# Causal attention and two feed-forward networks on one core: attention steps rebuilt, 512-token tiles, and part of the value product computed between the attention steps

## The edit

The kernel is written anew around the same computation. Lines and names below are cut from the diff; the parts left out are the loads, the semaphores and the cutting of weights.

- The networks run over five tiles of 512, 512, 512, 512 and 256 tokens instead of six of 384.
- In attention, q and k are turned together in five transposes and cut afterwards; the causal mask is added to the decay by GpSimd instead of by a matmul; the first query tile has 64 rows, not the last; both products with V of a head stand in one place of the step.
- The value products of three of the five tiles are computed in steps 10 to 33 of attention, as six groups of three matmuls a step, in two lumps of three groups; ScalarE copies each finished unit, which is stored to DRAM and loaded back when the gate of that unit is there.

```diff
-    T = 384
-    NT = TOK // T
+    T = 512
+    TILES = [(i * T, min(T, TOK - i * T)) for i in range((TOK + T - 1) // T)]
+    EARLY_TILES = 3
+    ORDER1 = [2, 0, 1, 4, 3]
+    GROUPS = 6
+    VAL_STEP = 10
...
+            def products(h):
+                pe.wait_ge(s_vlo, h + 1)
...
+                pe.wait_ge(s_ptlo, TURNS * h + TURNS)
...
+            def early(s, i):
+                g = group_at(s, i)
+                if g is None:
+                    return
+                n, tile, j, kk = early_unit(g)
+                if kk == 0:
+                    need(pe, s_ve, n - 1)
+                    if tile == 0:
+                        pe.wait_ge(s_wlo, j + 1)
+                if j == 0:
+                    pe.wait_ge(s_xlo, NK * tile + kk + 1)
+                last = up(ps[:, n % 2, :], wv[:, j], tile, kk)
+                if kk == NK - 1:
+                    last.then_inc(s_early, 1)
...
+            for s in range(STEPS):
+                turned, scored, more = 1 <= s <= NH, s < NH, s + 1 < NH
+                if scored:
+                    scores(s, 4)
+                for i in range(3):
+                    early(s, i)
+                if s >= 2:
+                    products(s - 2)
+                if turned:
+                    turn(s - 1, 1)
+                if scored:
+                    scores(s, 3)
+                if more:
+                    qk_turn(s + 1)
+                if turned:
+                    turn(s - 1, 2)
+                for i in range(3, 6):
+                    early(s, i)
+                if scored:
+                    scores(s, 2)
+                if turned:
+                    turn(s - 1, 3)
+                if scored:
+                    scores(s, 1)
+                    scores(s, 0)
+                if turned:
+                    turn(s - 1, 4)
...
+            def output(h):
+                act.wait_ge(s_pv, h + 1)
...
+            for s in range(STEPS):
...
+                if scored:
+                    exps(s, 4)
+                early(s, 0)
+                if s >= 2:
+                    output(s - 2)
+                early(s, 1)
+                if turned:
+                    pt_hi(s - 1, 1)
+                if scored:
+                    exps(s, 3)
+                early(s, 2)
+                if more:
+                    qk_hi(s + 1, 0)
+                    qk_hi(s + 1, 1)
+                if turned:
+                    pt_hi(s - 1, 2)
...
+                early(s, 3)
+                if scored:
+                    exps(s, 2)
+                if turned:
+                    pt_hi(s - 1, 3)
+                early(s, 4)
+                if scored:
+                    exps(s, 1)
+                    exps(s, 0)
+                early(s, 5)
+                if turned:
+                    pt_hi(s - 1, 4)
...
+            def gate(ti, j):
+                n = U1 * ti + j
...
+                for kk in range(NK):
+                    last = up(ps[:, n % 2, 0:tile_of(visit)[1]], gate_w(j), visit, kk)
+                last.then_inc(s_gate, 1)
+                if n >= N_EARLY:
+                    for kk in range(NK):
+                        last = up(ps[:, 2 + n % 2, 0:tile_of(visit)[1]], wv[:, j], visit, kk)
+                    last.then_inc(s_val, 1)
```

More of the change, by code:

```diff
@@ L178, in within_one, with at @@
-        def within_one(h):
-            return not isinstance(h, int) or h > 0
+        with ExitStack() as attention:
+            def at(name, shape, dt):
+                return attention.enter_context(nc.sbuf_tensor(name, shape, dt))
+            raw = at("raw", [P, 3, QT, 2, D], F32)
+            rawv = at("rawv", [P, 3, QT, D], F32)
+            q2 = at("q2", [P, 2, S], F32R)
+            k2 = at("k2", [P, 2, 2, S], F32R)
+            v2 = at("v2", [P, 3, QT, P], F32R)
+            probs = at("probs", [P, 2, PCOL[QT]], F32)
+            pt = at("pt", [P, 2 * PT_N], F32R)
+            decay = at("decay", [P, 2, S], F32)
+            xo = at("xo", [P, 2, S], F32)
@@ L244, in fused_kernel @@
         block = ctx.enter_context(nc.Block())
[L250 to L266, removed]
@@ L271, in at_hand @@
[L271 to L293, removed]
@@ new lines, in out_w, with slot2, part_slot @@
+        def out_w(j):
+            return go_slot(2 * j + 1)
+        def slot2(m):
+            return (gate_w, lambda j: wv[:, j], out_w)[m % 3](m // 3)
+        def part_slot(c):
+            if c < C_GO:
+                return wv[:, c]
+            if c < C_2:
+                return go_slot(c - C_GO)
+            return slot2(c - C_2)
+        CUT_STEP = {4 + j: [j] for j in range(U1)}
+        CUT_STEP.update({18 + i: [C_GO + i] for i in range(EARLY_GO)})
+        CUT_FIRST = [C_GO + EARLY_GO, C_GO + EARLY_GO + 1]
@@ new lines, in released, with early_unit, group_at @@
+        def released(eng, m):
+            j, last = m // 3, U1 * (len(ORDER1) - 1)
+            if m % 3 == 0:
+                eng.wait_ge(s_gate, last + j + 1)
+            elif m % 3 == 1:
+                eng.wait_ge(s_val, U1 + j + 1)
+            else:
+                eng.wait_ge(s_down, last + j + 1)
+        def early_unit(g):
+            n, kk = divmod(g, NK)
+            return n, n // U1, n % U1, kk
+        def group_at(s, i):
+            g = GROUPS * (s - VAL_STEP) + i
+            return g if VAL_STEP <= s and 0 <= g < NK * N_EARLY else None
@@ new lines, in store_x, with x_stored, store_early @@
+            def store_x(h):
+                b, hh = divmod(h, H)
+                sp.wait_ge(s_o, h + 1)
+                for a in range(2):
+                    sp.dma_start(x_d[a, hh // 2, hh % 2 * D:hh % 2 * D + D, b * S:(b + 1) * S],
+                                 xo[a * D:(a + 1) * D, h % 2, :]).then_inc(s_xst[h % 2], 16)
+            def x_stored(heads):
+                for i in range(2):
+                    need(sp, s_xst[i], 32 * len(range(i, heads, 2)))
+            def store_early(n):
+                tile, j = divmod(n, U1)
+                sp.wait_ge(s_ve, n + 1)
+                sp.dma_start(h_d[j, :, tile * T:(tile + 1) * T], gval[:, n % 2, :]).then_inc(s_vst[n % 2], 16)
@@ L485, in _ @@
[L485 to L503 removed]
+            load_decay(0)
+            load_decay(1)
+            load_v(1)
@@ new lines, in _ @@
+            parts = sorted(c for cs_ in CUT_STEP.values() for c in cs_)
+            for s in range(STEPS):
+                if 1 <= s and s + 1 < NH:
+                    sp.wait_ge(s_max, QT * s)
+                    load_decay(s + 1)
+                if s + 2 < NH:
+                    if s >= 1:
+                        sp.wait_ge(s_vlo, s)
+                        sp.wait_ge(s_qt, s)
+                    load_qk(s + 2)
+                    load_v(s + 2)
+                if s >= 2:
+                    store_x(s - 2)
+                if s + 1 < NH:
+                    double_k(s + 1)
+                for c in CUT_STEP.get(s + 1, []):
+                    load_part(c)
+                for i in range(GROUPS):
+                    g = group_at(s, i - 2)
+                    if g is not None and g % NK == NK - 1:
+                        store_early(early_unit(g)[0])
+                for visit, kk in ([X_END[s]] if s in X_END else []) + ([X_MID[s + 1]] if s + 1 in X_MID else []):
+                    x_stored(min(NH, H * VISITS[visit] + 2 * kk + 2 if visit < EARLY_TILES else H))
+                    load_x(visit, kk)
@@ new lines, in _, with loads_for @@
+            for n in range(N_EARLY - 1, N_EARLY):
+                store_early(n)
+            def loads_for(parts_):
+                for c in parts_:
+                    load_part(c)
+            x_stored(NH)
+            for i in range(2):
+                sp.wait_ge(s_vst[i], 16 * N_EARLY // 2)
+            loads_for(CUT_FIRST)
+            load_early(0)
+            load_early(1)
+            for ti in range(len(ORDER1)):
+                for j in range(U1):
+                    n = U1 * ti + j
+                    if n + 2 < N_EARLY:
+                        load_early(n + 2)
+                    if ti == 0:
+                        loads_for(CUT_GO[j])
+                    if ti == len(ORDER1) - 1:
+                        loads_for(CUT_2[j])
+                    visit = FIRST1 + ti + 1
+                    if 1 <= j <= NK and visit > 3:
+                        if visit < FIRST2:
+                            load_x(visit, j - 1)
+                        else:
+                            load_y(visit, j - 1)
+                    if j == 1 and ti > 0:
+                        store_y(ti - 1)
@@ new lines, in _ @@
+            store_y(len(ORDER1) - 1)
+            for tj in range(len(ORDER2)):
+                for u in range(U2):
+                    if tj == 0:
+                        loads_for(CUT_REST.get(u, []))
+                    if 1 <= u <= NK and tj + 1 < len(ORDER2):
+                        load_y(FIRST2 + tj + 1, u - 1)
+                    if u == 1 and tj > 0:
+                        store_out(tj - 1)
```

(211 more changed lines are left out.)

1227 lines of the change are left out of this document (448 added, 779 removed).

## The program it belongs to

```python
def _attn_ref(q, k, v, f):                 # 4 batches, 8 heads, 576 positions, 64 per head
    scores = scale * np.matmul(q, k.transpose(0, 1, 3, 2))
    cum = np.cumsum(np.log(np.clip(f, 0.0001, 1.0)), axis=-1)
    decay = cum[:, :, :, None] - cum[:, :, None, :]
    scores = np.where(causal, -1000000000.0, scores + decay)
    attn = np.exp(scores - np.max(scores, axis=-1, keepdims=True))
    attn = attn / (np.sum(attn, axis=-1, keepdims=True) + 1e-09)
    return np.matmul(attn, v)

x = attention, laid out as 2304 tokens x 512
gate = 1.0 / (1.0 + np.exp(-(x @ w_gate)))         # 512 x 1536
x = gate * (x @ w_val) @ w_out                     # 512 x 1536, 1536 x 512
h = x @ w_in                                       # 512 x 2048
out = np.where(h > 0.0, h, np.exp(np.minimum(h, 0.0)) - 1.0) @ w_out2   # 2048 x 512
```

## Baseline

| | before |
|---|---|
| time, median of 3 | 1118.34 us |
| span of the profiled execution | 1115.9 us |
| PE busy, matmuls | 1099.6 us, 99%, 6560 |
| DVE busy | 541.4 us, 49% |
| ACT busy | 428.3 us, 38% |
| POOL busy | 215.9 us, 19% |
| chain that ended last | PE 97% |
| chain by line | L1133, L1134, L1135 (three-matmul products) 20%, 19%, 19%; L1205 (last product) 18%; L1060 (probabilities by V) 6%; L1044 (turns) 5% |

### One profiled run, no edit

The page is one execution under the profiler, slowest core; times in us unless marked ns, Lnnn a source line. Parts: engine busy times, 40 slices in busy tenths (PEclk is TensorE's granted clock), DMA queues, the critical chain, the costliest instruction groups (busy, mean ns, idle before and its releaser), DMA issues.

```text
span 1115.9 us, 18776 instructions
## 1 busy us (share of the span) xinstructions
PE 1099.6 (99%) x6560; PEld 1029.4 (92%) x6560; DVE 541.4 (49%) x1312; ACT 428.3 (38%) x1087; POOL 215.9 (19%) x361
## 2 busy tenths in 40 slices
PE   6999999999999999999999999999999999999998
PEld 5888888889999999999999999999999999999997
DVE  7888888896852212122122256553433334343333
ACT  5999999983212212112122121232323223232222
POOL 6677777784001001001010000000000000000000
PEclk9999999999999999999999999999999999999999
DMA  6455555566432002020020034300101010010000
GB/s 157 123 142 135 130 138 136 140 178 188 127 95 85 1 10 76 1 87 1 1 85 1 1 113 132 115 19 1 57 1 57 1 41 16 0 56 0 29 1 29
DMA packets 107741, 75.46 MB, mean 68 GB/s; under 512 B 60768, under 2 KB 93536, under 8 KB 107680
## 3 DMA queue, kind: packets, MB, share of 16 engines
q1 hardware_dynamic: 107680, 74.62, 23.6%
HBM read 55.65 MB, written 18.95 MB: 67 GB/s over the span
## 4 chain that ended last, share of the span: by engine, by line
PE 97%; DVE 1%; SPq 1%; issue 1%; ACT 0%; DMA 0%; POOL 0%; DVEq 0%
PE ps L1133 20%; PE ps L1135 19%; PE ps L1134 19%; PE ps L1205 18%; PE ps L1060 6%; PE ps L1044 5%; PE ps L998 3%; PE ps L1019 2%; PE ps L1020 2%; PE ps L1001 1%; PE ps L1021 1%; PE ps L1027 1%; PE ps L1028 1%; SPq L326 0%; PE ps L1029 0%
## 5 line engine op out<-in xcount | busy, mean ns | idle before, releaser
L1205 PE MATMUL ps<-weights,hid 128*128 128x512 f32 x864 | 213.5, 391 | 0.7 <-DVE hid L767 0.7
L1205 PEld LDWEIGHTS ps<-weights,hid 128*128 128x128 f32 x864 | 160.7, 188 | 28.9 <-DVE hid L767 1.1
L1133 PE MATMUL ps<-acts_odd,weights 128*128 128x384 f32 x480 | 161.6, 337 | 0.8 <-issue 0.8
L1134 PE MATMUL ps<-acts_odd,weights 128*128 128x384 f32 x480 | 161.5, 336 | 0.0
L1133 PE MATMUL ps<-acts,weights 128*128 128x384 f32 x480 | 161.0, 335 | 0.4 <-DVE acts L767 0.4
L1135 PE MATMUL ps<-acts_odd,weights 128*128 128x384 f32 x480 | 161.4, 336 | 0.0
L1135 PE MATMUL ps<-acts,weights 128*128 128x384 f32 x480 | 161.0, 335 | 0.0
L1134 PE MATMUL ps<-acts,weights 128*128 128x384 f32 x480 | 160.7, 335 | 0.0
L916 DVE TENSOR_TENSOR probs<-ps,probs 128x384 f32<-128x384 f32 x72 | 40.1, 557 | 245.4 <-PE ps L1135 245.4
L767 DVE TENSOR_TENSOR hid<-probs,hid 128x384 fp32r<-128x384 f32 x168 | 94.1, 560 | 97.5 <-ACT hid L727 55.7
L933 DVE TENSOR_SCALAR probs<-probs 128x384 f32<-128x384 f32 x96 | 34.5, 360 | 179.6 <-ACT probs L725 179.6
(11 more groups left out here) (88 smaller groups left out, 1864.7 us busy)
## 6 DMA issues: line engine op xcount, KB each, us to landing
late<-cum_scratch SPq DMA_DIRECT2D x32, 288.0 KB, 3.4
x_scratch<-late SPq DMA_DIRECT2D x64, 144.0 KB, 2.4
stage<-in_moe_w_out_dram SPq DMA_DIRECT2D x28, 256.0 KB, 3.4
xraw<-x_scratch SPq DMA_DIRECT2D x6, 768.0 KB, 5.4
y_scratch<-probs SPq DMA_DIRECT2D x6, 768.0 KB, 4.2
xraw<-y_scratch SPq DMA_DIRECT2D x6, 768.0 KB, 5.5
raw<-in_q_dram SPq DMA_DIRECT2D x32, 128.0 KB, 2.4
raw<-in_k_dram SPq DMA_DIRECT2D x32, 128.0 KB, 2.5
```

The lines of the kernel that those rows point to most:

```text
L1133: nc.tensor.matmul(o, w(0), x(0), start=start, stop=False)
L1134: nc.tensor.matmul(o, w(0), x(1), start=False, stop=False)
L1205: last = nc.tensor.matmul(o, hid[:, r, a, m * P:(m + 1) * P], weights[:, at:at + DM], start=u == 0 and a + w_lo == 0, stop=u == U2 - 1 and ...
```

## Measured

Change in run time: +16.5%.

The changed kernel takes 1302.69 us (1300.56 to 1304.79) against 1118.09 us before: 1.165 times as long, 95% interval 1.1633 to 1.1666. The profiled execution spans 1300.2 us. One of the four executions of a later kernel, the one with its value matmuls at six places, fell in the slow state at 5945 us, and the ratio given for it is of the other three.

A forecast was written before the change was run, and what follows sets the result against it. A loop of ScalarE and VectorE, not TensorE alone, was to limit attention, TensorE the networks: 350 us of attention plus 750 of networks gave 1100 us, 1.6% faster. The range was 1068 to 1136 us.

The forecast's parts named there:

- The networks keep about 750 us: Networks: 432 value matmuls, 99 us, move into attention, leaving about 750 of 846 us; wider tiles bring almost nothing.
- A new step has 6 us of TensorE work, and 18 value matmuls add 4.1: Attention step: fewer transposes and no mask matmuls leave 6 us on TensorE; value matmuls add 4.1 us in 24 of 34.
- The loop of ScalarE and VectorE takes 9.3 us without and 10.5 us with value matmuls: Attention step: product, output copy and eight further ScalarE pieces before the next last block set 9.3 us, 10.5 in filled steps.
- The lumps of nine lie mostly under ScalarE's waits: Filled attention steps: the value matmuls, in lumps of nine, mostly run while ScalarE waits; such steps take 10.5 us.
- Steps of 10.3 and 11.3 us, or a lower granted clock, as the way to the other side: Attention: no overlap in the loop, or TensorE's clock falling in emptier steps; about 378 us, kernel 1128; slower had chance 0.29.

The follow-up runs named there:

- the better order: The changed kernel with the same instructions, buffers and transfers, both lumps of nine kept, in a second other order of the four engine queues: 1203.6 us, ratio 1.0778.

## Review

### Why the prediction was wrong

The forecast was 1100 us, of which 350 for attention and 750 for the networks; measured were 1302.7 us, 529 and 771.

The **main cause** of the loss is the attention step: it takes 15.0 us without and 16.4 us with value matmuls, against 7.6 us before, although ScalarE and VectorE are busy for under 60% of it (7.2 and 6.6 us of one of 15.05). The queues of the four compute engines, each worked through in its order, close a loop of waits around a step: product with V, high part, maximum, exponential, cuts of q and k, low part, and so on to the last low part, on which the next product waits. The runs show it: the same instructions, buffers and transfers in another order of the queues took 1203.6 us, 99 of the 184 us back; with the loads of the attention output issued at the start of the step as well, the kernel took 1157.7 us, 145 us back. The remaining 40 us were not taken apart by a run. They lie in attention, which takes 383 us in that last kernel beside 771 for the networks: its steps without value matmuls still take 10.5 us, and in one of them TensorE is busy for 8.04 of 10.40 us at a clock of 0.83.

Point by point:

- *The networks keep about 750 us.* Nearly right: 771 us, in which TensorE is busy 756.5 and idles 14.5, the longest wait 5.65 us before the first output product. The prediction prices the same piece of weights at 1.056 us over five wide tiles and 1.038 over six; its 3744 matmuls are 624 such pieces, so the wide tiles cost 11 us by its own prices, and its sum is 758 and not 750. No run changed the tile width alone.
- *A new step has 6 us of TensorE work, and 18 value matmuls add 4.1.* Right as far as the runs show: in the better order a step with both and no load takes 10.44 us, TensorE busy 10.29 at a clock of 1.00.
- *The loop of ScalarE and VectorE takes 9.3 us without and 10.5 us with value matmuls.* This is the step that failed: it measured 15.0 and 16.4 us. The loop itself was foreseen, with its first link, the product with V, and its last, the last turned block. But of what stands between, the prediction names only ScalarE's pieces, the output copy and eight more (the kernel has nine); it prices one copy, one exponential and one cut, and takes off an overlap that it gives no size. In the chain of the trace those pieces wait for one another through the other engines. Between them stand 0.61 us of maximum, 0.75 and 0.42 us of cuts of q and k, 0.56 and 0.70 us of low parts and 0.40 us of the next maximum, then 1.34 us of turns and 0.83 us of the last low part. Of one step of 15.05 us ScalarE's pieces are only 3.1; VectorE's are 4.3 and TensorE's 5.9, the product with V alone 3.25. That 10.5 us is also what the better order takes in a step with value matmuls is chance: there it is TensorE's work and not the loop.
- *The lumps of nine lie mostly under ScalarE's waits.* Partly. The first lump stood ahead of the product with V, which had its operand some 2 us earlier. With the six groups of three at six places the kernel took 1276.5 us, so the lumping costs 26 us, a seventh of the loss, and is not its main cause.
- *Steps of 10.3 and 11.3 us, or a lower granted clock, as the way to the other side, with 1128 us.* The direction was named, the size not (and the two steps add up to 376 us of attention, not 378). The clock did fall, to 0.73 in one step without value matmuls, where the product with V and the two matmuls ahead of it are 3.86 us of the chain, against 1.94 in a step with value matmuls, where the clock was up by then. That is 1.9 us in a step that is 7.5 us longer than before. Over the whole attention stage the clock rose from 0.83 to 0.96 in the best of the runs, with the same work: the lower clock follows the waits. Its own share was not isolated.
- *Not in the sum at all:* 16 loads of attention output between the steps. In the order of the change a step with one took up to 21 us; in the better order, issuing 13 of them earlier was worth 46 us.

### What to carry to other kernels

Where engines are filled to half and a step is long, write down the chain once around the step in the order of the queues, with the pieces of all engines, and add all of it; a sum over one engine's pieces is a lower bound, not a loop. A new order must be checked for every queue, the least busy too: a first other order put the scaling that the last turn needs behind a mask on GpSimd, which idled 5.2 us there, and the kernel took 1294.2 us, where the order without that fault (and with more moved) took 1203.6. And loads that engines will stand behind are issued when their data is there, not when the step gets to them.

### What the runs showed of the hardware

The granted clock followed the waits within a step. At the start of the first lump of one step (TensorE's timeline of the changed kernel) the same matmul is issued every 0.43 us, then every 0.23:

```profile
401.12 0.63 PE L979 MATMUL ps<-acts,wv 128*128 128x512 f32 x1
...
401.55 0.63 PE L980 MATMUL ps<-acts,wv 128*128 128x512 f32 x1
...
401.97 0.54 PE L981 MATMUL ps<-acts,wv 128*128 128x512 f32 x1
...
402.35 0.40 PE L979 MATMUL ps<-acts,wv 128*128 128x512 f32 x1
...
402.58 0.39 PE L980 MATMUL ps<-acts,wv 128*128 128x512 f32 x1
```

Some 6 us earlier the same matmuls were 0.23 us apart; in between TensorE had waited twice, 1.24 and 1.47 us. These are its two levels, 1.2 and 2.4 GHz. The Trainium skill ("TensorE: Matmul & The Clock Gate", section "Wait — 56ns, not 53.3ns?") gives 426.7 ns from start to start at 512 columns for the lower level and 215.7 ns for the upper. This trace agrees with the first (0.43 us) and shows somewhat more, 0.23 us, for float32r at the second. In a step without value matmuls, with a clock of 0.73, TensorE waited four times between two products with V, 1.81 us at most. So the first lump, itself in the way of the product with V, also had the clock up again when the product began. In the chain of a step with value matmuls the product's two first matmuls took 0.14 us and its ten others 1.80, against 0.61 and 3.25 in one without:

```profile
358.46 0.14 PE ps L969 x2
358.61 1.80 PE ps L974 x10
```

TensorE's timeline of the changed kernel has 1.92 to 1.95 us for the ten in all 24 steps with value matmuls and 3.35 to 3.44 in the eight without. With the groups at six places, and so three value matmuls ahead of the product instead of nine, it was 1.92 to 1.96 us in 18 of the 24 steps and 2.0 to 3.2 in the other six. That fits the steps with and without 18 value matmuls taking nearly the same time, 14.79 and 15.05 us; no run shows it as their only reason.
